# Gated scan and two mixtures of experts on one core: a shorter expert search, another layout of one-hot tables, and other work between the two layers

## The diff under test

What follows is the diff, cut to its core. The two first passes have six rounds in place of eight, so their floors are known to 16 keys and not to one; the floor is made from the last round's quarter. `fold_keep` moves to DVE, in rounds 6, 10, ..., 34, behind the two counts and ahead of the compare. The tables are laid out in pairs of tiles. The last `best_left` writes with the tile innermost. The first two gathers index by `row1` itself. The scatter past the end comes right behind them. The fills go out from SP (experts 0, 2, 4, 6) and ACT (1, 3, 5, 7) and no longer wait for block 0. PE has 45 unread products between the layers and 4 in place of 5 in the last rounds.

```diff
@@ sizes
+    ROUNDS_OF = [ROUNDS - 2, ROUNDS - 2, ROUNDS, ROUNDS, ROUNDS]
+    PASSES = len(ROUNDS_OF)
+    BEFORE = [sum(ROUNDS_OF[:k]) for k in range(PASSES)]
-        ohlo = [carve(P * PICK // 2, BF16).rearrange("p (r t) -> p r t", t=PICK) for _ in range(2)]
+        ohlo = [carve(P * PICK // 2, BF16).rearrange("p (q r t) -> p q r t", r=P, t=2) for _ in range(2)]
...
-        slots = arena[:, arena.shape[1] - P * PICK // 2:].bitcast(BF16).rearrange("p (r t) -> p r t", t=PICK)
+        slots = arena[:, arena.shape[1] - P:].bitcast(BF16).rearrange("p (r t) -> p r t", t=2)
@@ sync
-            for e in range(E):
+            for e in range(0, E, 2):
                 row = sp.value_load(fill_row[0:1, e:e + 1], min_val=e * ROWS2, max_val=e * ROWS2 + N)
-                if e == 1:
-                    sp.wait_ge(gathered[1], 16)
@@ gpsimd, def gather(g, par)
+                if isinstance(g, int) and g < 2:
+                    for s in range(SUB):
+                        pool.indirect_dma_start(
+                            xr[par][:, s, :], None, h_rows,
+                            bass.IndirectOffsetOnAxis(ap=row1[:, g * SUB + s:g * SUB + s + 1], axis=0)
+                            ).then_inc(row_gathered[par], 16)
+                    return
@@ gpsimd
             gather(1, 1)
+            (the scatter past the end, as it stood between the layers)
+            pool.wait_ge(scattered, 16 * SUB)
             pool.wait_ge(yrow_copied, 1)
             scatter_rows(1)
...
-            (the scatter past the end, after the last send)
@@ scalar, search
-                    n = ROUNDS * k + i
-                    if n >= PARTS + 1 and (n - PARTS - 1) % PARTS == 0 and n <= FOLDS + 1:
-                        fold_keep((n - PARTS - 1) // PARTS)
+                    n = BEFORE[k] + i
@@ scalar, between the layers
             exps(BL1 + 1)
+            wait_alone(act, (rows_given, 1))
+            for e in range(1, E, 2):
+                row = act.value_load(fill_row[0:1, e:e + 1], min_val=e * ROWS2, max_val=e * ROWS2 + N)
+                act.dma_start(y1_rows[ds(row, BLOCK), :].rearrange("(s p) d -> p s d", p=P), fill).then_inc(filled, 16)
             act.wait_ge(plan_made, 1)
@@ tensor
-                        keep_busy(5)
+                        keep_busy(4)
-                    mm = pe.matmul(..., ohlo[c % 2][:, :, t], named[c % 2][:, :, :, t], ...)
+                    mm = pe.matmul(..., ohlo[c % 2][:, t // 2, :, t % 2], named[c % 2][:, :, t // 2, :, t % 2], ...)
             ranks(BL1 + 1)
+            keep_busy(45)
             pe.wait_ge(plan_made, 1)
@@ vector
+            def fold_keep(i):
+                dve.wait_ge(fold_used, PARTS * (i + 1))
+                dve.tensor_copy(w2en[:, fold_expert[i], :, :], bank(5)[:, 0:FC * E].rearrange("p (c e) -> p c e", e=E)
+                                ).then_inc(fold_kept, 1)
@@ vector, quick_search, between the counts and the wait for summed
+                    n = BEFORE[k] + i
+                    if n >= PARTS + 2 and (n - PARTS - 2) % PARTS == 0 and n <= FOLDS + 2:
+                        fold_keep((n - PARTS - 2) // PARTS)
-                        dve.tensor_scalar(floor, nfull, bias2[:, 0:1], -0.5, ALU.subtract, ALU.add
+                        dve.scalar_tensor_tensor(out=floor, in0=nfull, scalar=q, in1=bias2[:, 0:1], op0=ALU.mult,
+                                                 op1=ALU.subtract).then_inc(floor_made, 1)
@@ vector, best_left
-                    step(dve.tensor_scalar(floor_e, bank(6)[:, 0:E], ROUND, None, ALU.add))
+                    step(dve.tensor_scalar(floor_e, bank(6)[:, 0:E], 0.5 - QUARTERS[ROUNDS_OF[k - 1] - 1], ROUND,
+                                           ALU.add, ALU.add))
-            step(best_left(PASSES, amask[:, :, :]))
+            step(best_left(PASSES, amask_f.rearrange("p (e t) -> p e t", e=E), lambda a: a.rearrange("p t e -> p e t")))
@@ vector, tables
-                tiles = lambda a, r: a[:, t0:t0 + PICK].unsqueeze(1).to_broadcast([P, r, PICK])
-                dve.tensor_tensor(ohhi[c % 2], slots[:, 0:T1, :], tiles(phi_b, T1), ALU.is_equal).then_inc(hi_made, 1)
+                tiles = lambda a, r: (a[:, t0:t0 + PICK].rearrange("p (q t) -> p q t", t=2).unsqueeze(2)
+                                      .to_broadcast([P, PICK // 2, r, 2]))
+                these = lambda r: slots[:, 0:r, :].unsqueeze(1).to_broadcast([P, PICK // 2, r, 2])
+                dve.tensor_tensor(ohhi[c % 2], these(T1), tiles(phi_b, T1), ALU.is_equal).then_inc(hi_made, 1)
```

More of the change, by code:

```diff
@@ L257, in gated_scan_two_moes @@
         pos_j = carve(TM, I32)
-        ohlo = [carve(P * PICK // 2, BF16).rearrange("p (r t) -> p r t", t=PICK) for _ in range(2)]
-        ohhi = [carve(T1 * PICK // 2, BF16).rearrange("p (r t) -> p r t", t=PICK) for _ in range(2)]
-        named = [carve(T1 * PICK, BF16).rearrange("p (k r t) -> p k r t", k=2, t=PICK) for _ in range(2)]
+        ohlo = [carve(P * PICK // 2, BF16).rearrange("p (q r t) -> p q r t", r=P, t=2) for _ in range(2)]
+        ohhi = [carve(T1 * PICK // 2, BF16).rearrange("p (q r t) -> p q r t", r=T1, t=2) for _ in range(2)]
+        named = [carve(T1 * PICK, BF16).rearrange("p (k q r t) -> p k q r t", k=2, r=T1, t=2) for _ in range(2)]
         phi_b, plo_b, tile_b = (carve(NTP // 2, BF16) for _ in range(3))
@@ L527, in _ @@
             gather(1, 1)
+            for s in range(SUB):
+                pool.tensor_copy(oi[:, s:s + 1], pcol[:, 2:3]).then_inc(oidx_copied, 1)
+            pool.wait_ge(oidx_copied, SUB)
+            for s in range(SUB):
+                pool.indirect_dma_start(
+                    out, bass.IndirectOffsetOnAxis(ap=oi[:, s:s + 1], axis=0), yout[:, s, :], None,
+                    bounds_check=N - 1, oob_is_err=False).then_inc(scattered, 16)
+            pool.wait_ge(scattered, 16 * SUB)
             pool.wait_ge(yrow_copied, 1)
@@ L553, in load_block @@
                                ).then_inc(gathered[1], 16)
[L556 to L562, removed]
             pool.wait_ge(xT_ready[0], BL1 + 1)
@@ L648, in fold_copy @@
                                ).then_inc(fold_copied, 1)
[L650 to L653, removed]
             act.wait_ge(keys_made, 1)
-            act.activation(slots, iota_f[:, :].unsqueeze(2).to_broadcast([P, P, PICK]), ACT.Copy).then_inc(slots_made, 1)
+            act.activation(slots, iota_f[:, :].unsqueeze(2).to_broadcast([P, P, 2]), ACT.Copy).then_inc(slots_made, 1)
             for k in range(PASSES):
                 act.wait_ge(mine_keyed, k + 1)
-                for i in range(ROUNDS):
+                for i in range(ROUNDS_OF[k]):
                     if i > 0:
-                        act.wait_ge(bias_set, (ROUNDS - 1) * k + i)
+                        act.wait_ge(bias_set, BEFORE[k] - k + i)
                     b2 = bias2_first if i == 0 else bias2
@@ L702, in _ @@
                 act.wait_ge(hi_made, c + 1)
-                act.activation(named[c % 2][:, 1, :, :], ohhi[c % 2], ACT.Copy, scale=pcol[:, 1:2]
+                act.activation(named[c % 2][:, 1, :, :, :], ohhi[c % 2], ACT.Copy, scale=pcol[:, 1:2]
                                ).then_inc(low_named, 1)
@@ L1279, in search @@
                                                   op0=ALU.mult, op1=ALU.add))
+            def fold_keep(i):
+                dve.wait_ge(fold_used, PARTS * (i + 1))
+                dve.tensor_copy(w2en[:, fold_expert[i], :, :], bank(5)[:, 0:FC * E].rearrange("p (c e) -> p c e", e=E)
+                                ).then_inc(fold_kept, 1)
             def quick_search(step, k, key):
-                for i, q in enumerate(QUARTERS):
+                for i, q in enumerate(QUARTERS[:ROUNDS_OF[k]]):
                     cand2_now, bias2_now = (cand2_first, bias2_first) if i == 0 else (cand2, bias2)
-                    last = i + 1 == ROUNDS
+                    last = i + 1 == ROUNDS_OF[k]
                     for c, (spare, first) in enumerate(((junk, 0), (junk2, BY_ACT))):
@@ L1387, in assign, with best_left @@
                 step(dve.tensor_tensor(eid[:, :], eid[:, :], take, ALU.add))
-            def best_left(k, own):
+            def best_left(k, own, turned=lambda a: a):
                 src = L[:, :, :]
@@ L1399, in best_left @@
                     step(dve.tensor_reduce(vmax[:, 0:NT], src[:, 0:NT, :], AX.X, ALU.max))
-                return dve.scalar_tensor_tensor(out=own, in0=src, scalar=1.0, in1=tb(vmax), op0=ALU.mult,
+                return dve.scalar_tensor_tensor(out=own, in0=turned(src), scalar=1.0, in1=turned(tb(vmax)), op0=ALU.mult,
                                                 op1=ALU.is_equal, accum_out=seen)
```

26 lines of the change are left out of this document (12 added, 14 removed).

## What the kernel has to compute

```python
# 1. gated scan
log_a = 8.0 * sigmoid(r_gate) * np.log(a_base); a_t = np.exp(log_a)
x_gated = np.sqrt(np.maximum(1.0 - a_t * a_t, 1e-06)) * sigmoid(i_gate) * x
for t in range(S): h = a_t[:, t] * h + x_gated[:, t]; y[:, t] = h
# 2. first layer: 8 experts, each takes exactly cap = N // 8 = 1264 tokens
logits = x @ w_gate
for idx in np.argsort(-logits.flatten()):        # best pair of token and expert first
    tok, e = idx // E, idx % E
    if assigned[tok] >= 0 or counts[e] >= cap: continue
    assigned[tok] = e; counts[e] += 1
out[mask] = np.maximum(x[mask] @ w1[e], 0.0) @ w2[e]
# 3. second layer: each token goes to its best expert, any number each
logits = xn @ en.T / tau; expert_idx = np.argmax(logits, axis=1)
out[mask] = gate_w[mask, None] * (np.maximum(x[mask] @ w1[e], 0.0) @ w2[e])
```

## Baseline

| | us |
|---|---|
| median of 3 runs (lowest, highest) | 1464.65 (1461.06, 1465.47) |
| the profiled execution, its own time | 1465.98 |
| its span | 1464.5 |
| TensorE busy | 1286.9 (88%) |
| VectorE busy | 838.4 (57%) |
| ScalarE busy | 728.7 (50%) |
| GpSimd busy | 464.5 (32%) |

### Profiler output for the unedited kernel

One profiled execution on the slowest core, in us unless ns is written; L12 is line 12 of the kernel. 1 busy time (PEld: TensorE's weight loads), 2 busy tenths in 40 slices (PEclk: granted clock), 3 DMA queues, 4 the chain that ended last, 5 costly groups with the idle time before them and its releaser, 6 DMA issues. The chain is left out here.

```text
span 1464.5 us, 28375 instructions
## 1 busy us (share of the span) xinstructions
PE 1286.9 (88%) x9338; PEld 1196.4 (82%) x9340; DVE 838.4 (57%) x2271; ACT 728.7 (50%) x1347; POOL 464.5 (32%) x585
## 2 busy tenths in 40 slices
PE   3656657887599999999999999489999999999997
PEld 3655656666259999999999999479999999999997
DVE  5778777666746665665666666534335444435332
ACT  5555644455327675666666666334334344334332
POOL 3344530000034444443444444322222222222222
PEclk9788766566779999999999999789999999999999
DMA  6566732210021231222223221252213331311111
GB/s 216 184 180 210 228 120 83 87 58 30 1 79 59 74 101 41 101 70 69 72 73 102 73 73 44 72 177 76 70 39 98 102 106 48 98 43 42 43 43 43
DMA packets 81201, 129.16 MB, mean 88 GB/s; under 512 B 7974, under 2 KB 63919, under 8 KB 81104
## 3 DMA queue, kind: packets, MB, share of 16 engines
q1 hardware_dynamic: 62448, 74.10, 15.9%
q0 software_dynamic: 18656, 53.81, 11.6%
HBM read 94.61 MB, written 35.10 MB: 89 GB/s over the span
## 5 line engine op out<-in xcount | busy, mean ns | idle before, releaser
L972 PE MATMUL ps<-xTh,w1h 128*128 128x256 f32 x1312 | 376.4, 287 | 5.3 <-issue 3.5
L976 PE MATMUL ps<-xTl,w1h 128*128 128x256 f32 x1312 | 372.9, 284 | 0.2 <-issue 0.2
L973 PE MATMUL ps<-xTh,w1l 128*128 128x256 f32 x1312 | 372.8, 284 | 0.0
L1569 DVE SCALAR_TENSOR_TENSOR hidl<-ps,hidh 128x512 fp32r<-128x512 f32 x328 | 225.7, 690 | 230.5 <-ACT hidh L696 221.8
L696 ACT ACTIVATE hidh<-ps 128x512 fp32r<-128x512 f32 x328 | 195.5, 596 | 250.9 <-PE ps L976 242.3
L972 PEld LDWEIGHTS ps<-xTh,w1h 128*128 128x128 f32 x1312 | 252.5, 192 | 6.3 <-issue 3.9
L973 PEld LDWEIGHTS ps<-xTh,w1l 128*128 128x128 f32 x1312 | 252.8, 193 | 1.7
L976 PEld LDWEIGHTS ps<-xTl,w1h 128*128 128x128 f32 x1312 | 253.0, 193 | 0.4 <-issue 0.4
L1009 PE MATMUL ps<-w2hl,hidh 128*128 128x512 f32 x672 | 239.9, 400 | 0.0
L993 PE MATMUL ps<-w2hl,hidh 128*128 128x264 f32 x640 | 185.1, 289 | 0.0
L995 PE MATMUL ps<-w2hl,hidl 128*128 128x264 f32 x640 | 182.1, 285 | 0.0
(11 more groups left out here) (280 smaller groups left out, 2266.7 us busy)
## 6 DMA issues: line engine op xcount, KB each, us to landing
w1st<-in_moe_w_dram SPq DMA_DIRECT2D x20, 1024.0 KB, 5.5
w2st<-in_moe_w_dram SPq DMA_DIRECT2D x19, 1024.0 KB, 5.5
xrow<-y_rows POOLq DMA_DIRECT2D x44, 258.0 KB
arena<-in_r_gate_dram SPq DMA_DIRECT2D x19, 512.0 KB, 4.8
arena<-in_i_gate_dram SPq DMA_DIRECT2D x19, 512.0 KB, 5.9
arena<-in_x_dram SPq DMA_DIRECT2D x19, 512.0 KB, 6.7
h_rows<-w2st POOLq DMA_DIRECT2D x19, 512.0 KB, 4.2
y_rows<-arena SPq DMA_DIRECT2D x8, 258.0 KB, 2.7
```

What stands on the lines that cost most here:

```text
L972: pe.matmul(o, wh, xTh[:, hf, :], start=(hf == 0), stop=False)
L973: pe.matmul(o, wl, xTh[:, hf, :], start=False, stop=False)
L976: mm = pe.matmul(o, wh, xTl[:, hf, :], start=False, stop=(hf == HB - 1))
L1569: dve.scalar_tensor_tensor(out=hidl[:, 2 * fp:2 * fp + 2, :].rearrange("p c t -> p (c t)"), in0=bank(fp), scalar=0.0, in1=hidh[:, 2 * fp:2 ...
```

## On the chip

Change in run time: -2.6%.

The changed kernel takes **1425.98 us** (median of 4 runs, 1424.07 to 1427.74), the kernel before 1464.59 beside it (1461.06 to 1465.47): a ratio of 0.9741, 95% interval 0.9718 to 0.9763, or 38.6 us less. Forecast were 1419, between 1406 and 1432. The profiled execution took 1427.51 us, its span is 1425.9; that of before was 1464.5.

| from ... to | before | after | gained | forecast |
|---|---|---|---|---|
| first to last compare of the search | 136.26 | 113.51 | 22.75 | 22.7 |
| last compare to block 0's turn, layer 1 | 56.04 | 44.12 | 11.92 | 10.9 |
| block 0 of layer 1 | 7.83 | 9.37 | -1.54 | 0 |
| block 1's turn to the last ranks | 498.04 | 494.20 | 3.84 | 0 |
| last ranks to block 3's turn, layer 2 | 55.77 | 54.16 | 1.61 | 12.4 |

A forecast was written before the change was run, and what follows sets the result against it. PE was full in the layers; in the search and between the layers a ring of waits was the limit. Savings 21.9 + 1.6 + 10.1 + 12.4 = 46.0 us gave 1420.0 profiled, 1419 median; range 1406 to 1432.

The forecast's parts named there:

- the narrower one: Whole kernel: the forecast's own range for the time, 1414 to 1424 us, given 50%.
- Search: Search for floors: fewer rounds and no ACT wait for PE's fold, -21.9 us, bounds -17 and -34.
- the copies: Search: ACT's eight waits for PE's folds cost 12.3 us; copies on DVE cost 0.6 back.
- The four rounds: Search: passes 1 and 2 lose long rounds, and folds keep their round number and all stay; 11.1 us.
- The turned floor: End of search: floor's turning behind four unread products at the lower clock, five before at the higher; costs 0.8 us.
- Last choice: Last L1400 behind the search: write now in order, read hops at about 1.23 us; -1.6 us, bounds -2.0 and -0.6.
- Tables: One-hot tables: PE's 40-byte stride was the limit, DVE becomes it at 3.34 us a chunk; -10.1 us.
- Gathers: First gathers and scatter past the end, layer 1: hidden behind PE's 40 unread products; 0, to -2.5 us.
- Between the layers: Stretch between layers: earlier fills free block 1's load, unread products keep the clock up; -12.4 us, bounds -14 and -1.
- all are out by 943.6 and landed by about 946.5: Between the layers: fills from two queues land early, so block 1's load waits only for block 0's turn at 947.9.
- the mark that the prediction itself named as wrong: Between the layers: block 0 landing after 949 would show the forecast wrong; it was expected at 947.3.
- The third rival: Between the layers: fills, block loads and weights collide or products stay slow; -1 to -9, time 1423 to 1431 us; 13%.

The follow-up runs named there:

- e5: Kernel before with only the eight copies of folded dots moved from ScalarE to VectorE a round later, all 40 rounds kept: 1449.8 us, ratio 0.99.
- e8: Changed kernel, all eight fills from SyncE without a wait, next weights held until block 0 landed (layer 2) or was gathered (layer 1): 1420.6 us, ratio 0.9691.
- e12: The same kernel as e11 without the 45 unread products: 1415.7 us, ratio 0.9669.
- e1: Changed kernel with the fills as before, all eight from SyncE, seven of them behind block 0's landing: 1427.7 us, ratio 0.975.
- e2: Changed kernel without the 45 unread products between the layers: 1425.6 us, ratio 0.9732.
- e7: Changed kernel with all eight fills issued from SyncE without a wait, none from ScalarE: 1421.0 us, ratio 0.9695.
- e3: Changed kernel with the second layer's first two weight loads waiting for block 0's landing: 1423.1 us, ratio 0.972.
- e9: Changed kernel, SyncE only: seven fills behind block 0, layer 2's weights behind block 1, layer 1's behind block 0's gathers; block 2 waits for fills: 1417.7 us.
- e11: Changed kernel, SyncE order first fill, block 0, second weights, seven fills awaited at second expert; layer 1's weights behind block 0's gathers: 1413.9 us, ratio 0.9654.
- e4: Kernel before with only the one-hot tables and the table of slots laid out in pairs of tiles: 1456.3 us, ratio 0.9942.
- e6: Changed kernel with 40 rounds again, passes 1 and 2 searching all 16 bits: 1435.95 us, ratio 0.9796.
- e10: The same kernel as e9 without the 45 unread products: 1418.0 us, ratio 0.9692.

## Looking back

### Why the prediction was right in sign and 7 us off

The time, 1426.0, lies in the range (1406 to 1432) and outside the narrower one (1414 to 1424). That it came so near owes something to luck: the stretch between the layers missed by 10.8 us and block 0 of layer 1 by 1.5, and 3.8 us that I had no term for, with 1.0 more up to block 0, hide part of that.

- *Search*: right, in size and by its steps. -22.0 with the floor's turning (-22.75 and +0.73), against -21.9; in parts, the copies brought more (13.6 us of passes in e5 against 11.7) as rounds 9, 17 and 25 had cost 1.4 us, not 1.0, and the copies cost next to nothing on DVE. The four rounds brought 9.4 to 9.8 against 11.1. The turned floor costs 0.73, forecast 0.8.
- *Last choice*: 1.30 us against 1.23 forecast, -1.5.
- *Tables*: right that PE was the limit and DVE would be, at an unchanged 3.34 us. The stage gave 11.4, not 10.1: I took the lower clock for the products, and it is up. By the rule of the Trainium skill, "Advanced Engine Details and Errata", section "SBUF Cachelines", the stride was the cost, and the trace agrees: a new product takes 0.08 us at the upper clock. If it took twice that at the lower, 0.16, then 0.13 of the old 0.289 was the stride, by this estimate. The rule of the Trainium skill, "Vector Engine (DVE) Microarchitecture Reference", section "Measured stream behaviour on trn2", would have had DVE slower here; with the repeated word as one operand it is not: 1600 elements in 0.99 us in either layout.
- *Gathers*: mis-sized. I put them at 0 as PE's 40 products covered them; those now run faster (8.79 us, were 11.04), and DMA is shared with the weights. PE waits 2.02 us, the clock falls, block 0 takes 1.54 longer. With the weights held back (e8 to e12) PE has no wait there, and 3 us come back against e1, e2 and e7. In e3, where nothing was changed in this place, the wait was 1.20 us and the clock stayed up all the same (block 0 7.87), so the fall itself varies.
- *Between the layers*: the step that failed is "all are out by 943.6 and landed by about 946.5". Issued they were (9.5 us after the last ranks, forecast 9.0). But I had left some 3 us from issue to landing, and the medians are 5.5 and 6.7. So block 0 landed 20.3 us after the last ranks, where 12.7 was forecast, and past the mark that the prediction itself named as wrong (949, or 14.4). I took the landing from the issue of 1.1 us each and priced the queue, where the term was bytes. So -1.6 in place of -12.4. What was right is the end of the stop ahead of block 1: its load stands behind block 0's turn. The third rival named this, with 4.7 MB in flight and "-1 to -9"; at 13% it was rated too low, and it placed the delay at block 1, where it fell on block 0. e3, e7 and e9 show it in steps (17.0, 14.9, 11.7 us to block 0 in place of 20.3), e11 that the 12.4 was nearly to be had: -10.9 against the kernel before.
- *What I did not forecast*: 3.84 us in layer 1, below. Without it the profiled executions would lie 34.7 us apart and not 38.6, as for a time of about 1430. Whether the runs that were not profiled differ in the same way isn't known; their medians are 38.6 apart too.

### What to carry to other kernels

Here a second queue made transfers start sooner, not land sooner. Add up the bytes between two waits, divide by the rate of the fullest window, and order them by who waits first, counting the engines that wait in their queue's order for data used much later. Where a wait is removed, look at what flew alone because of it. A copy in a ring of engines belongs where its wait is one that the next instruction has anyway.

### What the runs showed that I had not expected

*Layer 1's loop.* At the eleventh and twenty-first blocks, the first of the second and third turn of the loop over pairs of experts, PE stops, put down to "issue", in every kernel; the rows are of the kernel before and of the changed one.
```profile
555.02 0.38 PE L972 MATMUL ps<-xTh,w1h 128*128 128x256 f32 x1 [1.79 <-issue]
```
```profile
521.42 0.38 PE L976 MATMUL ps<-xTh,w1h 128*128 128x256 f32 x1 [1.34 <-issue]
```
Behind 1.79 us the clock fell (0.89 over the 16 us around it) and the block took 15.79 us; behind 1.34 it stayed at 1.00 and the block took 13.84. Of the 28 such blocks in the 14 profiled executions 7 are of the long kind (15.7 to 16.0 us, the others 13.8 to 14.3), two of them in the kernel before, none in the changed one, one each in e1, e3, e4, e6 and e12. So it comes and goes with the same code, and the 3.84 us between the two profiled executions are most likely chance. The length of the stop alone doesn't decide it: behind 1.82 and 1.84 us (e11, e10) the block took 14.3. What does stays open.

*A slow layout also had the slow clock.* Windows (columns as in rows 2) of the products of the tables: first of the kernel before, with columns 40 bytes apart, then of the changed one, with 4 bytes. e5 (old layout) shows the same 0.50 over 20 us, e4 (new layout) 1.00.
```profile
400.00:405.00 5.00, 5.00 (x18) 2.51 (x17) 3.39 (x3) 1.63 (x1) 0.00 (x0) 0.50 0.00 0
```
```profile
370.00:373.00 3.00, 1.18 (x16) 1.11 (x16) 2.96 (x4) 1.30 (x2) 0.00 (x0) 1.00 0.00 0
```
PE was busy all the time at 0.50; at 1.00 it is busy 39% of the window shown, and 46% from 373 to 382. All four had the clock up just ahead of the first product, and the idle time there doesn't order them (1.70 us in e5, which fell; 1.82 in the changed kernel, which did not). Here the busier PE had the lower clock; why it fell was not tried.
